# A chunked complex-decay attention: the keys by time are loaded from DRAM instead of transposed on TensorE

### Which function is being tuned?

```python
mag = np.sqrt(a_re * a_re + a_im * a_im)
scale = np.minimum(mag, 0.999) / (mag + 1e-06)
a_re_n, a_im_n = (a_re * scale, a_im * scale)
for t in range(S):
    ar, ai = (a_re_n[:, :, t, :, None], a_im_n[:, :, t, :, None])
    new_re = ar * S_re - ai * S_im
    new_im = ar * S_im + ai * S_re
    kv = np.einsum('bhd,bhe->bhde', k[:, :, t], v[:, :, t])
    S_re, S_im = (new_re + kv, new_im)
    y[:, :, t] = np.einsum('bhd,bhde->bhe', q[:, :, t], S_re)
...
x = _moe_ref(x=x, **moe_kwargs)      # routed experts
return _moe2_ref(x=x, **moe2_kwargs) # (max(0.01 h, h)) @ w_out
```

### Which lines change?

The transposes of the keys by channel, their two banks' copies by ScalarE and the waits for them are taken out. SyncE stores each piece of scaled keys to an internal DRAM tensor once it is made; GpSimd's queue loads the keys of a chunk with time on the partitions, into one of two buffers laid over the first stage's temporaries. VectorE waits for the store before it writes over a piece's buffer. The load of chunks 0 and 1 waits for all stores of the group, a later one for the products two chunks before. In chunk 0 the products stand behind the outputs instead of ahead of them.

```diff
-    sqr, sqi, m2, r0, r2, e, u, n2, w0, z = (temps[:, i * W:(i + 1) * W] for i in range(10))
+    sqr, sqi, m2, r0, r2, e, u, w0, n2, z = (temps[:, i * W:(i + 1) * W] for i in range(10))
...
-    KB = mem("k_by_time", NH * D2)[:CHUNK].rearrange("p (u h d) -> p u h d", u=NQ, h=QUAD)
+    KB = temps[:CHUNK, 2 * NH * D:2 * NH * D + 2 * NH * D2].rearrange("p (a h d) -> p a h d", a=2, h=NH)
...
+                def load_keys(c):
+                    if c >= 2:
+                        pool.wait_ge(s_G, g * 2 * (NC - 1) + 2 * (c - 1))
+                    else:
+                        for n in s_kstore:
+                            pool.wait_ge(n, g * (NP // 2) * 16 + (NP // 2) * 16)
+                    pool.dma_start(KB[:, c % 2], kbv[bass.ds(g * NH, NH), c].rearrange("n t d -> t n d")).then_inc(s_kb[c % 2], 16)
+
                 load_values(0)
                 load_values(1)
+                load_keys(0)
+                load_keys(1)
                 for c in range(2, NC):
+                    if c < NC - 1:
+                        load_keys(c)
                     load_values(c)
...
+                def store_k(s):
+                    sp.wait_ge(s_kq, g * NP + s + 1 + START)
+                    sp.dma_start(k_dram[bass.ds(g * P, P), s * PIECE * D2:(s + 1) * PIECE * D2],
+                                 ks[:, s % 2].rearrange("p l c d -> p (l c d)")).then_inc(s_kstore[s % 2], 16)
...
+                    if s >= 2:
+                        store_k(s - 2)
+                store_k(NP - 2)
+                store_k(NP - 1)
...
                 for t in range(NC):
-                    for j in range(NQ if t < NC - 1 else 0):
-                        act.wait_ge(s_kt, g * (NC - 1) * NQ + t * NQ + j + 1)
-
-                        if t:
-                            act.wait_ge(s_G, g * 2 * (NC - 1) + 2 * t)
-                        nc.scalar.copy(KB[:, j], psK[j % 2]).then_inc(s_kb, 1)
...
                         if s >= 2:
                             dve.wait_ge(s_tr, g * TR + 2 * NB * (s - 1) + START)
+                            dve.wait_ge(s_kstore[s % 2], g * (NP // 2) * 16 + s // 2 * 16)
                         else:
                             dve.wait_ge(s_tr, g * (TR - 1) + START)
+                            dve.wait_ge(s_kstore[s % 2], g * (NP // 2) * 16)
...
-                        if t == NC - 1:
-                            continue
-                        if m >= 2:
-                            pe.wait_ge(s_kb, g * (NC - 1) * NQ + m - 1 + START)
-                        for i in range(QUAD):
-                            ins = nc.tensor.transpose(psK[j % 2][:, i], KT[:, j * QUAD + i, t], ident[:D2, :D2])
-                        ins.then_inc(s_kt, 1)
                     pe.wait_ge(s_vload[t % 2], g * 8 * NC + 16 * (t // 2 + 1))
-                    if t < NC - 1:
+                    def products():
+
+                        pe.wait_ge(s_kb[t % 2], g * len(range(t % 2, NC - 1, 2)) * 16 + 16 * (t // 2 + 1))
                         for j in range(2):
-                            pe.wait_ge(s_kb, g * (NC - 1) * NQ + t * NQ + (j + 1) * NQ // 2 + START)
                             if t:
                                 pe.wait_ge(s_st, g * NC + t + 1)
                             for i in range(HB):
                                 h = j * HB + i
-                                ins = nc.tensor.matmul(psG[j][:, i], KB[:, h // QUAD, h % QUAD], V[:, t % 2, h],
-                                                       start=True, stop=True)
+                                ins = nc.tensor.matmul(psG[j][:, i], KB[:, t % 2, h], V[:, t % 2, h], start=True, stop=True)
                             ins.then_inc(s_G, 1)
+
+                    if 0 < t < NC - 1:
+                        products()
...
                         ins.then_inc(s_y, 1)
+                    if t == 0:
+                        products()
                     if t < NC - 1:
```

More of the change, by code:

```diff
@@ L38, with attention @@
 SMALLEST = 1e-24
-def attention(nc, q, k, v, a_re, a_im, x_dram, decayed, mem, parts, psum, sem):
+def attention(nc, q, k, v, a_re, a_im, x_dram, k_dram, decayed, mem, parts, psum, sem):
     B, H, S, D = q.shape
@@ L57, in attention @@
     xv = x_dram.rearrange("(b c t) n -> c t b n", b=B, t=CHUNK)
+    kbv = k_dram.rearrange("(n c) (t d) -> n c t d", c=NC, t=CHUNK)
     A = mem("a", 2 * AB * W).rearrange("p (c a w) -> p c a w", c=2, a=AB)
@@ L76, in attention @@
     V, state = V_wide[:, :, 0:NH], state_wide[:, 0:NH]
-    assert 2 * NH * D <= 10 * W
+    assert 2 * NH * D + 2 * NH * D2 <= 8 * W
     grown, turned = (temps[:D2, i * NH * D:(i + 1) * NH * D].rearrange("p (h e) -> p h e", h=NH) for i in range(2))
@@ L94, in attention @@
     psA = [psum[n][:CHUNK, 0:QUAD * CHUNK].rearrange("p (h t) -> p h t", h=QUAD) for n in (0, 1)]
-    psK = [psum[n][:CHUNK, 0:QUAD * D2].rearrange("p (h d) -> p h d", h=QUAD) for n in (2, 3)]
     HB = NH // 2
@@ L120, in attention @@
     s_mask = sem("scores_masked_ready")
-    s_kt = sem("k_by_time_ready")
-    s_kb = sem("k_by_time_copied")
+    s_kstore = [sem("k_scaled_stored_even"), sem("k_scaled_stored_odd")]
+    s_kb = [sem("k_by_time_loaded_even"), sem("k_by_time_loaded_odd")]
     s_y = sem("y_ready")
@@ L208, in _ @@
             act.sem_inc(s_yc, START)
-            act.sem_inc(s_kb, START)
             act.sem_inc(s_xs, START)
@@ L494, in _ @@
                             pe.wait_ge(s_mask, g * NC * NQ + START)
-                            pe.wait_ge(s_kb, g * (NC - 1) * NQ + START)
                         tile = (qs if j < NB else ks)[:, s % 2]
@@ L1376, in program @@
     x_dram = nc.dram_tensor("x_rows", (N, DM), F32, kind="Internal").ap()
+    k_dram = nc.dram_tensor("k_rows", (B * H * S // CHUNK, CHUNK * 2 * D), F32, kind="Internal").ap()
     sorted_y_dram = nc.dram_tensor("sorted_y", ((NS + 1) * TILE, DM), F32, kind="Internal").ap()
@@ L1401, in program @@
             parts.append(scope.enter_context(nc.sbuf_tensor("swap_rounded", [2 * D, 2 * D], F32R))[:, :])
-            attention(nc, q, k, v, a_re, a_im, x_dram, decayed, take, parts, psum, sem)
+            attention(nc, q, k, v, a_re, a_im, x_dram, k_dram, decayed, take, parts, psum, sem)
             taken[0] = 0
```

### Where does the old version spend its time?

How to read it: one execution, slowest core, us unless ns; L and a number is a source line. 1 busy time by engine, 2 the same in 40 slices (tenths; PEclk the granted TensorE clock), 3 DMA queues, 4 the chain that set the end, 5 groups by cost and what they waited for, 6 DMA issues and landing times. The chain is left out here.

```text
span 1235.1 us, 18840 instructions
## 1 busy us (share of the span) xinstructions
PE 911.0 (74%) x6265; PEld 839.8 (68%) x6266; DVE 590.7 (48%) x1397; ACT 419.5 (34%) x803; POOL 75.2 (6%) x113
## 2 busy tenths in 40 slices
PE   0222499931222899783999899499999999999999
PEld 0221499931221799742777677499989899899998
DVE  6999835539999454315121222252332515143241
ACT  4566433234665432130111211142332414132241
POOL 1000000000000000000010101311010101000000
PEclk9956599975655799985999999799999999999999
DMA  4121212112120021191964451301010101100000
GB/s 110 63 77 59 85 31 59 40 41 75 41 97 19 7 53 40 40 328 41 346 217 140 146 207 44 100 20 51 13 51 13 45 26 31 38 25 32 13 7 20
DMA packets 46048, 89.27 MB, mean 72 GB/s; under 512 B 4417, under 2 KB 31297, under 8 KB 45601
## 3 DMA queue, kind: packets, MB, share of 16 engines
q1 hardware_dynamic: 36128, 67.66, 16.0%
q0 software_dynamic: 4224, 12.98, 4.2%
q10 hardware_dynamic: 5632, 7.87, 2.1%
HBM read 72.76 MB, written 15.73 MB: 72 GB/s over the span
## 5 line engine op out<-in xcount | busy, mean ns | idle before, releaser
L498 PE MATMUL bank<-attention 128*96 128x128 f32 x384 | 78.7, 393 | 236.0 <-ACT attention L260 147.2
L498 PEld LDWEIGHTS bank<-attention 128*96 128x96 f32 x384 | 68.8, 187 | 245.0 <-ACT attention L260 155.5
L1338 PE MATMUL bank<-dense_xT,w_in_split 128*128 128x384 f32 x1152 | 208.9, 342 | 19.6 <-DVE dense_xT L1281 18.5
L1338 PEld LDWEIGHTS bank<-dense_xT,w_in_split 128*128 128x128 f32 x1152 | 205.4, 193 | 23.2 <-DVE dense_xT L1281 21.1
L1353 PE MATMUL bank<-w_out_split,dense_hT 128*128 128x384 f32 x1152 | 201.7, 335 | 0.0
L1353 PEld LDWEIGHTS bank<-w_out_split,dense_hT 128*128 128x128 f32 x1152 | 199.5, 188 | 0.0
L1289 DVE TENSOR_TENSOR leaky<-low,bank 128x384 f32<-128x384 f32 x128 | 70.6, 554 | 61.6 <-ACT low L1313 61.3
L1313 ACT ACTIVATE low<-bank 128x384 f32<-128x384 f32 x128 | 63.0, 492 | 108.1 <-PE bank L1338 108.1
L1281 DVE TENSOR_TENSOR dense_xT<-bank,dense_xT 128x384 fp32r<-128x384 f32 x24 | 12.1, 552 | 174.2 <-ACT dense_xT L1307 174.0
L549 PE MATMUL bank<-attention 96*96 96x96 f32 x512 | 85.9, 249 | 0.2
L551 PE MATMUL bank<-attention 96*96 96x96 f32 x512 | 85.2, 248 | 0.0
(11 more groups left out here) (173 smaller groups left out, 1314.9 us busy)
## 6 DMA issues: line engine op xcount, KB each, us to landing
w_even<-in_moe_w SPq DMA_DIRECT2D x8, 1536.0 KB, 10.1
w_odd<-in_moe_w SPq DMA_DIRECT2D x8, 1536.0 KB, 9.3
attention<-in_a_re SPq DMA_DIRECT2D x16, 288.0 KB, 2.9
attention<-in_a_im SPq DMA_DIRECT2D x16, 288.0 KB, 3.2
attention<-in_v POOLq DMA_DIRECT2D x16, 288.0 KB, 4.9
attention<-in_k SPq DMA_DIRECT2D x16, 288.0 KB, 3.7
attention<-in_q SPq DMA_DIRECT2D x16, 288.0 KB, 4.1
x_rows<-attention ACTq DMA_DIRECT2D x16, 288.0 KB, 2.6
```

Of the source, the lines that this page charges most:

```text
L498: ins = nc.tensor.transpose(psT[n % 4][:D2, i * P:(i + 1) * P], tile[:, (j % NB) * TPB + i].rearrange("p c d -> p (c d)"), ident)
L1338: ins = nc.tensor.matmul(psH[f % 3], W_in[:, a, k, f * P:(f + 1) * P], xT[:, b, k], start=(k == 0 and (a, b) == SPLIT[0]), stop=(k == KD - ...
```

### How fast was the old version?

| what | value |
|---|---|
| time before, median of 3 runs | 1238.13 us (1237.03 to 1238.51) |
| the profiled execution | 1236.71 us, its span 1235.1 us |
| TensorE busy (weight loads) | 911.0 us, 74% of the span (839.8 us) |
| VectorE busy | 590.7 us, 48% |
| ScalarE busy | 419.5 us, 34% |
| GpSimd busy | 75.2 us, 6% |
| moved from and to HBM | 72.76 MB read, 15.73 MB written |

### What happened to the run time?

Slower: a run takes 3.1% more time than it did.

The changed kernel takes 1276.19 us, the median of 4 runs (1274.02 to 1278.64), against 1237.58 us before: 1.0312 times as long, with an interval of 1.0287 to 1.0337. It is slower by 38.6 us.

A forecast was written before the change was run, and what follows sets the result against it. In the stage by chunks TensorE was taken as busy, with its products bound by VectorE's chain to the state. The sum was 1238.1 - 1.8 + 0.8 - 1.0, about 1236 us, range 1231 to 1241.

The forecast's parts named there:

- The transposes leave, but the chain of VectorE bounds the products, so a chunk gains about 0.15 us.: Stage by chunks, twelve chunks: products wait for VectorE's state, so they move about 0.15 us each, 1.8 us saved in all.
- Chunk 0 loses about 0.4 us a group, as its state work has no TensorE work over it.: Chunk 0 of both groups: 1.3 us of transposes saved, 1.68 us of state work uncovered, 0.8 us lost in all.
- The saved transposes are worth more in the second group's chunk 0, perhaps 1 us.: Second group, around chunk 0: at a clock of 0.67 a saved transpose is worth more, perhaps 1 us gained.
- Stores and loads of keys hide.: Stores leave while VectorE bounds the first stage; the first load has chunk 0's scores and outputs over it; no time added.
- The way to slower that was named: First chunk or two, both groups: TensorE's pauses keep the clock near 0.67, ending near 1248 us; slower had chance 0.15.

### Why was the prediction wrong?

The forecast was 1236 us, two less than before, in a range of 1231 to 1241; 1276.19 us were measured. The step that failed is a term that the sum put at nothing: it priced all the work that stays on TensorE at the clock of before. The main cause of the measured time is that TensorE's granted clock fell in the stage by chunks. Without the transposes TensorE stops for VectorE's masks twice in a chunk (0.16 and 0.47 us at the higher clock), and, as the products of chunk 0 now stand behind the outputs, for 1.11 us ahead of the swap of that chunk; its clock then falls from 1.00 to 0.50 in some of the chunks. Of chunks 1 to 6 of both groups, counted from 0, the eight in which it was at 0.50 for a while took 13.43 to 18.94 us, the four others 12.93 to 13.18. Both stages together lost 26.9 of the attention's 41.0 us. Putting the transposes back with nobody reading them, while the keys still came from DRAM, brought the kernel from 1276.2 to 1256.7 us and the clock over the stages from 0.80 and 0.87 to 0.96 and 1.00. Leaving the transposes out of the kernel before, with no store and no load, made its attention end 22.3 us later. The second cause is the place of the store in SyncE's list: VectorE waited 13.9 us for it in the first stages, and with the store ahead of the load of decays both first stages took what they had taken before.

The kernel before had one chunk of this kind in each group already: the last, whose keys are not needed by a later chunk and which has no transposes. TensorE's timeline shows the same stops for the masks in it:

```profile
251.22 0.92 PE L517 MATMUL bank<-attention 96*96 96x96 f32 x8 [0.16 <-DVE attention L441]
252.62 0.92 PE L517 MATMUL bank<-attention 96*96 96x96 f32 x8 [0.48 <-DVE attention L441]
```

So the pauses could have been read before the change. What they would do to the clock could not: in that chunk it stayed at 1.00 to the end of the stage, in both groups.

- **"The transposes leave, but the chain of VectorE bounds the products, so a chunk gains about 0.15 us."** The mechanism held. At a clock of 1.00 a chunk took 12.93 us against 13.02, a gain of 0.09 us out of 1.33 us of removed work. What failed is the step from there to a sum: it counted the time of the work that was left at the clock of before, where the two stages lost 26.9 us. Where a busy engine's filler goes and a wait of another engine shows through, the work that is left is not sure to keep its price.
- **"Chunk 0 loses about 0.4 us a group, as its state work has no TensorE work over it."** The pause was there, 1.11 us ahead of the swap in both groups, and the term was sized rightly where the clock held: 1.68 us for the uncovered work less 1.3 us for the saved transposes had been counted, and with the transposes put back unread and the store moved ahead, so that the new order was what was left, the first group's chunk 0 took 1.67 us longer than before and its stage 1.83. In the second group the stage was 2.68 us longer, 0.96 of it in chunk 0 and 1.50 in chunk 1, as the scores behind the pause ran at the lower level there.
- **"The saved transposes are worth more in the second group's chunk 0, perhaps 1 us."** The term had nothing under it. The clock of 0.67 was read from 410 to 420 us, a stretch that is mostly the end of the first stage; the chunk's scores began at 417.58 us, and its transposes already ran as fast as in the first group (four in 0.33 us, from 418.31 to 418.64), as TensorE's timeline of the kernel before shows:

```profile
418.31 0.49 PE L525 MATMUL bank<-attention 96*96 96x96 f32 x4
418.64 0.84 PE L517 MATMUL bank<-attention 96*96 96x96 f32 x8
```

- **"Stores and loads of keys hide."** The loads did in the changed kernel: the products of chunk 0 followed the outputs with no gap in TensorE's timeline (in the first group the products began at 173.84 us, TensorE being busy from 168 to 176 us throughout). With the store moved ahead alone, the first group's products waited 0.93 us for the first load. The store didn't hide. The forecast read VectorE as the bound of the first stage and took the store to be beside it, without following SyncE's list: the store stood behind a load that waits for the running products of a later piece, so the keys that VectorE had finished scaling by 56.24 us left at 83.16 us, and VectorE, which wanted their buffer again at 85.8 us, idled until 87.92 us. A wait in another engine's list had become a part of VectorE's chain. That step cost 14.2 us by the trace, and moving the store ahead gave all of it back.
- **The way to slower that was named**, pauses that keep the clock low through the first chunk or two, had the right mechanism and the wrong extent. It priced one or two slow chunks a group, 1248 us, and a slower kernel got a chance of 0.15. The stops for the masks come in the chunks that follow too, and in the changed kernel the clock fell anew from 1.00 in chunks 4 and 6 of the first group (at 229 and 259.5 us) and in four chunks of the second.

The Trainium skill, page "TensorE: Matmul & The Clock Gate", section "HAM oscillation — how this bites in real kernels", describes a loop whose bursts of matmuls are broken by waits and which drops to the lower clock over and over. The trace agrees that the level falls again and again (0.50 at 180 us, 1.00 at 200 us, 0.50 at 230 us); there the waits are for transfers, here they are for masks and no single one in the later chunks is longer than 0.47 us.

What stays open is why one chunk falls and the next, with the same pauses, doesn't: chunks 2, 3 and 5 of the first group held 1.00. The time differs from run to run as well: with the store moved ahead and the pauses left, four runs of one program spread from 1256 to 1273 us, with a mean clock over the whole kernel of 0.871 in the shortest and 0.848 in the longest. Nor does a run separate the pauses from the work that is missing: taking the transposes out did both at once, and putting them back undid both.

### What carries over to other kernels?

Work that looks removable because it hides under another engine's chain may be what keeps TensorE's clock up: before taking it out, ask whether TensorE will be left with pauses, and price the remaining work at both levels (here 12.93 us for a chunk at the higher one and up to 18.94 for one mostly at the lower). When a transfer is added to a queue that already carries waits, write the queue's list out and look at what the entry ahead of it waits for; a store that frees a buffer belongs ahead of loads that wait for later work. And when an engine has fewer instructions but more busy time after a change, look at the granted clock by stage before any wait.

### What did the runs show of the hardware?

- Pauses of 0.16 and 0.47 us within a chunk of 12.9 us came before falls of the granted clock to 0.50 in some chunks, with no transfer added: the kernel before without its transposes and ScalarE's copies of them had a mean clock of 0.86 and 0.83 over the two stages, against 1.00, and ended the attention 22.3 us later. The pauses as such are not separated from the missing work.
- The 16 transpose instructions a chunk that nobody reads, 1.33 us by the timeline of the kernel before, shortened the two stages of the changed kernel by 20.6 us, with 70 to 83 GB/s of transfers beside them in the two kernels.
- Kernels whose clock fell this way scattered more from run to run: 1256 to 1273 us in four runs with the store moved ahead, 1274.02 to 1278.64 us in four runs of the changed kernel, while the kernel before stayed within 1235.96 and 1238.77 us in eight.
